# Turning the rows of x for the expert tiles with VectorE instead of TensorE

### What does this kernel compute?

```python
def _moe_ref(x, expert_emb, tau, w1, w2):          # x: 2304 x 512, from the attention stage
    xn = x / (np.linalg.norm(x, axis=-1, keepdims=True) + 1e-06)
    en = expert_emb / (np.linalg.norm(expert_emb, axis=-1, keepdims=True) + 1e-06)
    logits = xn @ en.T / tau                       # 8 experts
    expert_idx = np.argmax(logits, axis=1)
...
    for e in range(E):
        mask = expert_idx == e
        h = np.maximum(x[mask] @ w1[e], 0.0)       # 512 -> 1024
        out[mask] = gate_w[mask, None] * (h @ w2[e])
    return out

def _moe2_ref(x, w_in, w_out):                     # 512 -> 2048 -> 512
    h = x @ w_in
    return np.maximum(0.01 * h, h) @ w_out

def reference(...):
    x = _attn_ref(q, k, v)    # a banded and a downsampled attention, summed
    x = _moe_ref(x, ...)
    return _moe2_ref(x, ...)
```

### Which lines change?

For tiles 1 to 24 the rows are no longer loaded as whole rows by one transfer (128 rows of 2176 bytes) and turned by TensorE into PSUM. Sixteen transfers a tile bring them in pieces: each moves, for 32 of the 512 columns, four squares of 32 x 32 elements, 128 runs of 128 bytes, so that each square lies in the partitions where its columns belong. One VectorE instruction on 128 x 512 then transposes every 32 x 32 square, from SBUF to SBUF (`xraw`). ScalarE and VectorE read `xraw` instead of the PSUM bank for the two parts. VectorE's turn stands before its first rest of the third quarter of the tile's chunks. Tile 0 keeps its way, with a buffer and a semaphore of its own.

```diff
--- before.py
+++ after.py
@@ -85,6 +85,7 @@
 NB = N // TB
 NF = FF // P
 TT = TB // P
+QD = 32
 
 
 def build(nc, qT, kT, vtok, emb, tau, w1, w2, win, wout, out):
@@ -163,13 +164,15 @@
         vd = put("vd", [KD, 3, 2, 2 * D])
         vpool = put("vpool", [KD, 2, 2, 2, 2 * D])
         put = packer(LOW + 3 * SLOTB, MISC)
-        xr = put("xr", [P, 2, XW])
+        xq = put("xq", [P, 2, KC, P])
+        xraw = put("xraw", [P, KC * P])
         xThi = put("xThi", [P, KC * P], F32R)
         xTlo = put("xTlo", [P, KC * P], F32R)
         hs = put("hs", [P, 2, 512])
         hThi = put("hThi", [P, 2, KC * P], F32R)
         hTlo = put("hTlo", [P, 2, KC * P], F32R)
         y_sb = put("y_sb", [P, DM])
+        xr = at("xr", [P, KC, P], F32, LOW + 3 * SLOTB + 2 * KC * P * 4)
         put = packer(LOW + 3 * SLOTB, MISC)
         fhi = put("fhi", [P, 4, TB], F32R)
         flo = put("flo", [P, 4, TB], F32R)
@@ -318,6 +321,7 @@
         s_wq = [sem(f"s_wq{n}") for n in range(4)]
         s_w = sem("s_w")
         s_xl = [sem(f"s_xl{i}") for i in range(2)]
+        s_xfirst = sem("s_xfirst")
         s_mx = sem("s_mx")
         s_mxhi = sem("s_mxhi")
         s_mxlo = sem("s_mxlo")
@@ -490,7 +494,7 @@
             for b in range(B - 2):
                 sp.wait_ge(s_scat[b], 16 * (TILES[b][1] - TILES[b][0]))
             sp.wait_ge(s_o6, NPAIR)
-            sp.dma_start(xr[:, 0, :], xs[DUMMY:DUMMY + P, :]).then_inc(s_xl[0], 16)
+            sp.dma_start(xr[:], xs[DUMMY:DUMMY + P, :].rearrange("p (c n) -> p c n", n=XC)[:, :, 0:P]).then_inc(s_xfirst, 16)
 
             sp.wait_ge(s_zstart, 1)
             def zero_rows(e):
@@ -500,7 +504,12 @@
             def load_x(t, half):
                 at_row = row1_i[0:1, 0:1] if t == 1 else row_i[0:1, t:t + 1]
                 row = sp.value_load(at_row, min_val=0, max_val=DUMMY)
-                sp.dma_start(xr[:, half, :], xs[bass.ds(row, P), :]).then_inc(s_xl[half], 16)
+                for c in range(KC):
+                    for d in range(P // QD):
+                        at = c * XC + d * QD
+                        sp.dma_start(xq[d * QD:(d + 1) * QD, half, c, :].rearrange("j (a i) -> j a i", i=QD),
+                                     xs[bass.ds(row, P), at:at + QD].rearrange("(a j) i -> j a i", j=QD))\
+                            .then_inc(s_xl[half], 16)
 
             def store_y(t):
                 sp.wait_ge(s_yev, t + 2)
@@ -1075,22 +1084,15 @@
                     m = pe.matmul(dst, lhs[l], rhs[r], start=(start and n == 0), stop=(stop and n == 2))
                 return m
 
-            def turn_x(t, at):
-                pe.wait_ge(s_xl[at], 8 * (t - at) + 16)
-                pe.wait_ge(s_mxlo, t + 1)
-                for c in range(KC):
-                    m = pe.transpose(banks[:, XB, c * P:(c + 1) * P], xr[:, at, c * XC:c * XC + P], ident[:])
-                m.then_inc(s_mx, 1)
-
             def gather_x():
                 pe.wait_ge(s_xr, 2 * NPAIR)
                 for j in range(MT):
                     if j in (0, 2):
                         pe.wait_ge(s_hot, 2 if j == 0 else 3)
                     gather_rows(B - 1, j, j, False)
-                pe.wait_ge(s_xl[0], 16)
+                pe.wait_ge(s_xfirst, 16)
                 for c in range(KC):
-                    m = pe.matmul(banks[:, XB, c * P:(c + 1) * P], xr[:, 0, c * XC:c * XC + P], ident[:],
+                    m = pe.matmul(banks[:, XB, c * P:(c + 1) * P], xr[:, c, :], ident[:],
                                   start=False, stop=(c == KC - 1))
                 m.then_inc(s_mx, 1)
 
@@ -1157,21 +1159,17 @@
                     m = pe.transpose(banks[:, bank, i * NQ:(i + 1) * NQ], yg[:, i, k * P:(k + 1) * P], ident[:])
                 m.then_inc(s_zt, 1)
 
-            def tile(t, at, last):
+            def tile(t, last):
 
                 if t:
                     turn_h(t, 0)
                     hidden(t, 1, chunk_no(t, 0), ring_at(0))
-                    if not last:
-                        turn_x(t + 1, at)
                     project(t, 0, chunk_no(t, HC), ring_at(HC))
                 else:
                     hidden(t, 1, chunk_no(t, 0), ring_at(0), range(0, CH))
                     turn_h(t, 0)
                     hidden(t, 1, chunk_no(t, 0), ring_at(0), range(CH, KC))
-                    project(t, 0, chunk_no(t, HC), ring_at(HC), range(0, KC - 1))
-                    turn_x(t + 1, at)
-                    project(t, 0, chunk_no(t, HC), ring_at(HC), range(KC - 1, KC))
+                    project(t, 0, chunk_no(t, HC), ring_at(HC))
                 turn_h(t, 1)
                 if last:
                     pe.wait_ge(s_g, 16 * TT)
@@ -1185,8 +1183,8 @@
             gather_x()
             hidden_first()
             for t in range(NT - 1):
-                tile(t, (t + 1) % 2, False)
-            tile(NT - 1, 0, True)
+                tile(t, False)
+            tile(NT - 1, True)
 
 
 
@@ -1399,7 +1397,7 @@
 
             def round_x(t):
                 act.wait_ge(s_mx, t + 1)
-                act.activation(xThi[:], banks[:, 0, :], ACT.Copy).then_inc(s_mxhi, 1)
+                act.activation(xThi[:], xraw[:], ACT.Copy).then_inc(s_mxhi, 1)
 
             def relu(t, half, n):
                 act.wait_ge(s_ed, n + RING)
@@ -1839,9 +1837,13 @@
                     dve.tensor_tensor(elo[:, ring_at(k), :], wslot[:, chunk_cols(offs[dt], matrix, half, c)],
                                       ehi[:, ring_at(k), :].bitcast(F32), ALU.subtract).then_inc(s_elo, 1)
 
+            def turn_x(t):
+                dve.wait_ge(s_xl[t % 2], 16 * KC * (P // QD) * ((t + 1) // 2))
+                dve.transpose(xraw[:], xq[:, t % 2].rearrange("p c n -> p (c n)")).then_inc(s_mx, 1)
+
             def rest_of_x(t):
                 dve.wait_ge(s_mxhi, t)
-                dve.tensor_tensor(xTlo[:], banks[:, 0, :], xThi[:].bitcast(F32), ALU.subtract).then_inc(s_mxlo, 1)
+                dve.tensor_tensor(xTlo[:], xraw[:], xThi[:].bitcast(F32), ALU.subtract).then_inc(s_mxlo, 1)
 
             def rest_of_h(t, half):
                 dve.wait_ge(s_hthi, 2 * t + half + 1)
@@ -1876,6 +1878,7 @@
                     rest_of_chunk(1, 0, 3)
                     return
                 off2 = load_tile(t + 1)
+                turn_x(t + 1)
                 rest_of_chunks(t, range(2 * HC, 3 * HC), (off, off2))
                 rest_of_x(t + 1)
                 rest_of_chunks(t, range(3 * HC, 4 * HC - 1), (off, off2))
@@ -1895,6 +1898,7 @@
                 rest_of_chunks(0, range(HC + 1, 2 * HC), (0,))
                 dve.wait_ge(s_tab, 1)
                 off2 = load_tile(1)
+                turn_x(1)
                 rest_of_chunks(0, range(2 * HC, 2 * HC + 1), (0, off2))
                 rest_of_x(1)
                 rest_of_chunks(0, range(2 * HC + 1, 3 * HC + 1), (0, off2))
```

### What did one profiled run look like?

One profiled execution on the slowest core, in us unless ns is written; L12 is line 12 of the kernel. 1 busy time (PEld: TensorE's weight loads), 2 busy tenths in 40 slices (PEclk: granted clock), 3 DMA queues, 4 the chain that ended last, 5 costly groups with the idle time before them and its releaser, 6 DMA issues.

```text
span 861.3 us, 16207 instructions
## 1 busy us (share of the span) xinstructions
PE 847.0 (98%) x5873; PEld 726.3 (84%) x5876; DVE 540.4 (63%) x785; ACT 507.0 (59%) x911; POOL 200.1 (23%) x279
## 2 busy tenths in 40 slices
PE   7999999999999999999999999999999999999998
PEld 4887787888888888888888989998998998999997
DVE  7788878999999999999985543233233233223222
ACT  5888877898898889889974432222222223223222
POOL 8778864920010041510010002002002002001000
PEclk9999999999999999999999999999999999999999
DMA  9779686278576566421020002002002001000001
GB/s 246 209 233 255 197 271 230 91 271 298 210 259 229 193 160 246 117 76 51 26 62 1 1 1 75 0 1 73 0 0 73 0 0 49 24 0 17 21 0 37
DMA packets 44866, 92.66 MB, mean 108 GB/s; under 512 B 4616, under 2 KB 23928, under 8 KB 40704
## 3 DMA queue, kind: packets, MB, share of 16 engines
q1 hardware_dynamic: 34752, 43.95, 17.6%
q0 software_dynamic: 9872, 47.53, 15.6%
q10 hardware_dynamic: 176, 0.31, 0.2%
HBM read 72.97 MB, written 18.81 MB: 107 GB/s over the span
## 4 chain that ended last, share of the span: by engine, by line
PE 86%; POOL 8%; issue 3%; DVE 1%; ACT 1%; DMA 0%; POOLq 0%; SPq 0%; DVEq 0%; ACTq 0%
PE banks L1075 77%; PE banks L1137 2%; POOL pin L590 2%; PE banks L1082 1%; POOL vpool L598 1%; POOL vpool L599 1%; POOL pool_a L581 1%; PE banks L1057 1%; POOL pool_a L578 1%; PE banks L1157 1%; POOL qd L579 1%; DVE elo L1839 1%; POOL kd L582 1%; PE banks L994 1%; POOL xs L616 1%
## 5 line engine op out<-in xcount | busy, mean ns | idle before, releaser
L1839 DVE TENSOR_TENSOR elo<-wslot,ehi 128x1024 fp32r<-128x1024 f32 x196 | 237.4, 1227 | 18.9 <-ACT ehi L1392 12.1
L1392 ACT ACTIVATE ehi<-wslot 128x1024 fp32r (+1 forms) x196 | 205.9, 1059 | 18.6 <-PE banks L1075 17.7
L1933 DVE SCALAR_TENSOR_TENSOR fg<-fraw 128x384 f32<-128x384 f32 x96 | 53.5, 558 | 219.5 <-ACT fraw L1516 219.5
L1516 ACT ACTIVATE fraw<-banks 128x384 f32<-128x384 f32 x96 | 47.2, 492 | 234.1 <-PE banks L1075 234.1
L1075 PE MATMUL banks<-zhi,winhi 128*128 (+1 forms) x384 | 131.3, 342 | 0.2 <-DVE winlo L1857 0.2
L1075 PE MATMUL banks<-zhi,winlo 128*128 (+1 forms) x384 | 129.4, 337 | 0.0
L1075 PE MATMUL banks<-zlo,winhi 128*128 (+1 forms) x384 | 128.9, 336 | 0.0
L1075 PE MATMUL banks<-wouthi,flo 128*128 128x512 f32 x288 | 114.0, 396 | 0.0
L1075 PE MATMUL banks<-woutlo,fhi 128*128 128x512 f32 x288 | 113.7, 395 | 0.0
L1075 PE MATMUL banks<-wouthi,fhi 128*128 128x512 f32 x288 | 112.1, 389 | 0.5 <-issue 0.3
L809 POOL DMA_INDIRECT out_x<-o_sb,row_tok x15 | 14.6, 975 | 318.1 <-ACT o_sb L1507 315.1
(11 more groups left out here) (238 smaller groups left out, 1443.3 us busy)
## 6 DMA issues: line engine op xcount, KB each, us to landing
wslot<-in_w POOLq DMA_DIRECT2D x24, 1024.0 KB, 6.8
wslot<-in_w SPq DMA_DIRECT2D x8, 1024.0 KB, 6.8
xr<-xs SPq DMA_DIRECT2D x25, 272.0 KB, 2.9
ys<-y_sb SPq DMA_DIRECT2D x25, 256.0 KB, 2.9
qb<-in_qT SPq DMA_DIRECT2D x16, 288.0 KB, 4.1
vq<-in_vtok SPq DMA_DIRECT2D x32, 144.0 KB
kb<-in_kT SPq DMA_DIRECT2D x15, 288.0 KB, 5.7
vwin<-in_vtok SPq DMA_DIRECT2D x16, 245.0 KB
```

The costliest lines, as they stand in the source:

```text
L1392: act.activation(ehi[:, ring_at(k), :], wslot[:, chunk_cols(offs[dt], matrix, half, c)], ACT.Copy).then_inc(s_ehi, 1)
L1516: act.activation(fraw[:, f % 2, :], banks[:, f % 2, 0:TB], ACT.Copy).then_inc(s_fhev, 1)
L1839: dve.tensor_tensor(elo[:, ring_at(k), :], wslot[:, chunk_cols(offs[dt], matrix, half, c)], ehi[:, ring_at(k), :].bitcast(F32), ALU.subtra ...
L1933: dve.scalar_tensor_tensor(out=fg[:, f % 2, :], in0=fraw[:, f % 2, :], scalar=0.01, in1=fraw[:, f % 2, :], op0=ALU.mult, op1=ALU.max).then ...
```

### What were the times without the change?

| what | value |
|---|---|
| time, median of 3 (lowest to highest) | 864.93 us (864.56 to 868.96) |
| profiled execution, its own time | 863.02 us |
| its span | 861.3 us |
| granted TensorE clock, mean | 0.999 |
| PE busy | 847.0 us (98%) |
| DVE busy | 540.4 us (63%) |
| ACT busy | 507.0 us (59%) |
| DMA packets | 44866, of them 4616 under 512 B |

### Faster or slower?

The edit cost 2.2% of the run time.

The changed kernel takes 884.33 us (median of 4 runs, 882.26 to 885.51) against 865.01 us for the kernel before (4 runs as well): 1.0217 of the time before, 95% interval 1.0181 to 1.0252. It is slower by about 19 us; whether by more than 2% these runs leave open. The profiled execution took 885.32 us, with a span of 883.6 us, 22.3 us longer than that of before; the profiled execution of before (863.02 us) was quicker than the median of that kernel.

A forecast was written before the change was run, and what follows sets the result against it. It took TensorE to set the expert stage's pace. Terms -8.6 + 2.4 + 5.5 + 9 = +8 us, less a bit for overlap, gave 870 us, between 857 and 886.

The forecast's parts named there:

- crowded DMA engines: Transfers: 2048 runs of 128 bytes a tile meet weight loads; 1.5 us for each of six experts, 9 us, least certain.
- TensorE sets the pace, and its turn holds it for 0.36 us a tile: Expert stage: TensorE busy all 12.30 us of a steady tile; removing its turn of x 24 times saves 8.6 us.
- all on the path: Steady expert tiles: the whole 8.6 us of TensorE's removed turns was claimed to shorten the kernel.
- VectorE would give back 0.1 us a tile: Steady tile: VectorE's added 0.52 us pass makes it about 12.0 us busy, giving back 0.1 us a tile, 2.4 us.
- the two moves on the compute engines: Expert tiles: TensorE's turn removed, -8.6 us, and VectorE's turn added, +2.4 us.
- The first load, exposed once for 5.5 us: Load issued at 140.05 us: fifteen more issues of 0.37 us land it some 5.5 us later, counted once.

The follow-up runs named there:

- the rows zeroed first: The changed kernel with all eight blocks of rows zeroed ahead of tile 1's load, not one in each of tiles 1 to 7: 878.53 us, 1.0174.

### Why was the forecast right in direction and range, and short by 14 us?

The forecast was 870 us within 857 to 886 us, slower more likely than not; measured were 884.3 us against 865.0 us. Its main cause was another than the one it gave most weight to, and the direction came out right in part by luck: without the 9 us that it gave to crowded DMA engines, which hardly cost anything, its own terms add up to -0.7 us.

The main cause is SyncE's queue. The change turns one issue a tile into sixteen, and these hold the in-order queue for 8 to 10 us of a tile of 12.3 us. In tiles 1 to 7 the same queue also waits for a block of zeroed rows to land, 2 to 5 us after its issue, and issues the store of y behind the next load. Together that takes about as long as a tile at first (12.1, 12.2 and 11.5 us from load to load, where before the queue ran ahead at 4.7 to 6.6 us) and then longer (15.5, 13.8 and 15.4 us). So the store of y comes late (for tile 0 at 172.98 us instead of 154.23 us), ScalarE waits up to 5.5 us for the single y buffer, and TensorE behind it. With the same 2048 runs of 128 bytes a tile issued by four transfers instead of sixteen the kernel took 868.35 us, 0.48% over the kernel before instead of 2.2%; with the sixteen pieces alone, TensorE still turning x, it took 883.24 us, the whole loss.

1. "TensorE sets the pace, and its turn holds it for 0.36 us a tile": the hold is what the kernel's timeline showed, but "all on the path", 8.6 us, was too much. With no turn on any engine the tile fell from 12.32 to 12.17 us, 0.15 us and not 0.36. The turn stood just ahead of a product that waits for the rest of h, and filled that wait; once gone, TensorE waits there (a distance of 0.39 us where products otherwise follow at 0.23 us, which is 0.16 us of the missing 0.21).

2. VectorE would give back 0.1 us a tile, with a turn of 0.52 us taken from a copy of the same size. The instruction takes 0.70 us. Standing in order ahead of the rest of x, it makes the product after the turn of h start 0.60 us after it instead of 0.36 us. VectorE's turn costs 0.28 us a tile: 12.45 us with it, 12.17 without, both with one transfer a tile. So the two moves on the compute engines, forecast at -6.2 us together, came to +2 us: with one transfer a tile and the turn on VectorE the kernel took 866.69 us against 864.32. The Trainium skill, "VectorE: DVE Perf Modes", section "The three transpose paths", says that VectorE's transpose turns 32 x 32 blocks each for itself and lists it as the quicker path than TensorE for a 128 x 128 tile of bf16, 311 against 390 ns. Here the blocks are as it says, which is why the rows have to come in squares, but for 128 x 512 of fp32 the trace has 702 ns on VectorE against 0.36 us of TensorE's time.

3. The first load, exposed once for 5.5 us: right as far as tile 1. Its sixteen issues run from 139.75 to 147.63 us and VectorE waited 6.05 us at the first turn; tile 1 came 5.3 us late. What followed was left out: after the wait TensorE's clock was granted at 0.50, and tile 2 was 2.0 us later still.

4. Crowding of the DMA engines by 128-byte runs while weights load, 9 us: this step failed. The small runs put the packets of the queue that holds SyncE's transfers (q1 in the profile) from 34752 to 86976, and its share of the DMA engines only from 17.6% to 20.3%. Against a kernel with one transfer a tile, the same number of small runs in four transfers cost 1.7 us more by the medians (868.35 against 866.69 us), with overlapping intervals, and in the profiled executions 1.4 us of that was there at the first load already. The forecast priced an issue, used it for tile 1 and then dropped it: 16 issues a tile were never set against the length of a tile and what else the queue has to do in it. Measured from tile 1 to tile 8, this is 15.3 us. Slower landings by themselves don't cost it. The median store of y took 4.1 us to land instead of 2.9 (the longest 8.8 instead of 7.6), the weights that GpSimd loads 7.2 us instead of 6.8, a block of zeroed rows 3.3 us, as before (3.4). With four issues a tile the first two were as slow, 4.5 and 7.3 us, and the kernel lost 4.0 us in place of 19.3: with short issues the queue had slack for them. The Trainium skill, "DMA: Bandwidth & Descriptors", section "Rules for kernel authors", says that spreading transfers over several issuing engines gives no bandwidth and only saves issue time. No run here spreads the issues over engines; what issue time can be worth on one queue they do show, since shortening the issues gave back 15 us with the same bytes in the same runs. Here an issue of a piece is 0.317 us, and two follow each other at 0.5 us.

The parts make up the difference of the two profiled executions: counted from tile 0, 5.3 us at tile 1, 15.3 us to tile 8, and 1.9 us over the 16 tiles after it (0.12 us each), 22.5 us in all where the spans differ by 22.3 and the medians of all runs by 19.3. Some of the 15.3 us is TensorE's clock, such as the 2.0 us between tiles 1 and 2. How the rest divides between the waits for zeroed rows, late stores and the clock is not settled: with the rows zeroed first the 15.3 us shrank to 2.7 us, but the first load came 4 us later still, and the kernel took 878.53 us.

### What carries over to other kernels?

When a transfer is cut into pieces, multiply the issue time by the pieces and set it against the period of the loop that issues them, with everything else in that in-order queue, waits included; here 16 x 0.5 us in a tile of 12.3 us, with a wait for zeroed rows in each of the first tiles, made the stores late, and four issues of the same runs mended it. Work taken off the busiest engine is worth its time only if nothing waits right behind it; look at what the next instruction needs and when that was ready. A turn moved to an engine at 11.5 us of a 12.3 us tile is paid by whatever stands behind it in order.

### What did the runs show of the hardware?

After a wait of 5.33 us TensorE's granted clock was 0.50, its lower level of 1.2 GHz, for some 5 us: products took 0.63 us and followed each other at 0.43 us instead of 0.23, so the wait cost about 2.4 us more (12 products x 0.20 us). The same was seen after the wait at the first turn (0.50 from 150 to 156 us). With the single transfer a tile, where TensorE's longest wait from 136 to 240 us was 0.9 us, the mean granted clock was 0.999.

The time of an issue grows slowly with what it holds: 0.317 us for 128 runs of 128 bytes, 0.582 us for 512 of them, 0.559 us for 512 runs of 512 bytes, 0.348 us for 128 runs of 2176 bytes. In these four it goes far more with the number of runs than with the bytes, and much less than in proportion.
